# First-layer operands turned through memory by 32x32 blocks instead of on TensorE

## The edit

- "xn" of chunks 0 to 22 and "u" of chunks 1, 3 to 5, 7 to 11, 13 to 17 and 19 to 24 are no longer turned by TensorE. The chunk is stored to a scratch in memory, loaded back in eight transfers whose runs are 32 elements, so that each 32x32 block stands where it belongs, and VectorE's `transpose`, which turns 32x32 blocks in place, writes it to the ring's bank. TensorE goes on turning the others: "u" of chunks 0, 2, 6, 12 and 18, "xn" of chunks 23 and 24.
- For those "u" chunks the mix is made at place 0 of the step before, and their tokens are loaded at place 8 of the step before that; the store is at place 2, the load back at place 8. "xn" is stored at place 15 and loaded back at place 1 of the next step.
- Rounding and splitting of turned operands comes one or two places later on ScalarE and VectorE.
- The two weight matrices of block one are loaded later in the first sequence, and VectorE rounds and splits them (ScalarE and GpSimd did).

```diff
+
+
+def mixed_late(c):
+    return c == 2 or (c < CHUNKS - 1 and c % PER_BATCH == 0)
+
+
+def mixed_early(c):
+    return c < CHUNKS and not mixed_late(c)
+
+
 def count_entries():
 
     order = [("u", 0, k) for k in range(KB)]
@@ -158,13 +168,26 @@
 
     order = [("mix", 0, i) for i in range(2)]
     for t in range(CHUNKS + 1):
+        order += [("mix", t + 1, i) for i in range(2) if mixed_early(t + 1) and 2 * i < tiles(t + 1)]
         order += [("a", t, i) for i in range(2) if t < CHUNKS and 2 * i < tiles(t)]
-        order += [("mix", t + 1, i) for i in range(2) if t + 1 < CHUNKS and 2 * i < tiles(t + 1)]
+        order += [("mix", t + 1, i) for i in range(2) if mixed_late(t + 1) and 2 * i < tiles(t + 1)]
         order += [("b", t - 1, i) for i in range(2) if t and 2 * i < tiles(t - 1)]
     return {e: n for n, e in enumerate(order)}
 
 
...
+
+
+def by_memory(x, c):
+    return c < CHUNKS - 2 if x == "x" else c > 0 and mixed_early(c)
+
+
+def stored_earlier(x, c):
+    return sum(by_memory(x, k) for k in range(c))
+
+
+TURN = {e[:2]: n for n, e in enumerate(e for e in ENTRY if e[0] in "ux" and e[2] == 0 and by_memory(*e[:2]))}
 
...
+    turn_scr = {x: nc.dram_tensor(f"{x}_scr", [CHUNK, D], F32).ap() for x in "ux"}
...
-        xn = mem.sb("xn", [128, NT, D])
+        xn, blocks = mem.sb("xn", [128, NT, D]), mem.sb("blocks", [128, KB, CHUNK])
...
                         load_f(2)
-                    if i == 7:
-                        sp.wait_ge(tail_cleared, 2)
-                        load_raw(0)
-                    if i == 9:
-                        load_raw(1)
+                sp.wait_ge(tail_cleared, 2)
+                load_raw(0)
                 sp.dma_start(v_raw[:], V).then_inc(v_loaded, 16)
                 sp.dma_start(gains[:], gain.rearrange("(k p) -> p k", p=128), allow_slow_non_contiguous=True).then_inc(gains_loaded, 16)
                 all_stored(2 * PAIRS)
                 for i in range(A_IN):
                     load_c(i)
+                    if i == 2:
+                        load_raw(1)
                 for i in range(PAIRS):
                     n = 2 * PAIRS + i
                     if i + A_IN < PAIRS:
...
 
+            def store_turn(x, c):
+
+                n = tiles(c)
+                if x == "u":
+                    sp.wait_ge(pair_taken, SUM["mix", c, n // 2 - 1] + 1)
+                else:
+                    sp.wait_ge(xn_ready, NT * c + n)
+                earlier = [k for k in range(c) if by_memory(x, k)]
+                if earlier:
+                    sp.wait_ge(blocks_taken, KB * (TURN[x, earlier[-1]] + 1))
+                source = tokens[c % 4] if x == "u" else xn
+                sp.dma_start(turn_scr[x][0:n * 128].rearrange("(i p) d -> p i d", p=128), source[:, 0:n, :]).then_inc(turn_stored[x], 16)
+
+            def load_blocks(x, c):
+
+                n, w = TURN[x, c], tiles(c) * 128
+                sp.wait_ge(turn_stored[x], 16 * (stored_earlier(x, c) + 1))
+                wait(sp, blocks_taken, KB * n)
+                for k in range(KB):
+                    for a in range(4):
+                        column = 128 * k + 32 * a
+                        sp.dma_start(blocks[32 * a:32 * a + 32, k, 0:w].rearrange("r (b c) -> r b c", c=32),
+                                     turn_scr[x][0:w, column:column + 32].rearrange("(b r) c -> r b c", r=32)).then_inc(blocks_loaded, 16)
+
             def load_late(m):
                 matrix, k = ((w1_b, KB), (w2_b, M))[m]
                 wait(sp, late_split, M * m)
@@ -513,6 +563,7 @@
 
             first_batch()
             load_tokens(0)
+            load_tokens(1)
             sp.wait_ge(matrix_split, 8)
...
                     c = t + 1
-                    first_of_batch = c % PER_BATCH == 0 and c < CHUNKS - 1
-                    if c < CHUNKS and p == (7 if first_of_batch else 4 if c == 2 else 1):
-                        if first_of_batch:
-                            all_out_stored(3 * PAIRS * (c // PER_BATCH))
+                    if mixed_early(c + 1) and p == 8:
+                        load_tokens(c + 1)
+                    if mixed_late(c) and p == 7:
                         if c == 2:
                             sp.wait_ge(late_split, 2 * M)
+                        else:
+                            all_out_stored(3 * PAIRS * (c // PER_BATCH))
                         load_tokens(c)
+                    if t and p == 1 and by_memory("x", t - 1):
+                        load_blocks("x", t - 1)
+                    if mixed_early(c) and p == 2:
+                        store_turn("u", c)
+                    if mixed_early(c) and p == 8:
+                        load_blocks("u", c)
+                    if by_memory("x", t) and p == PLACES - 1:
+                        store_turn("x", t)
                     if t and p == PLACES - 1:
                         store_tokens(t - 1)
...
                 for i in range(PAIRS):
                     n = PAIRS + i
-                    if i >= PAIRS - 8:
-                        m, k = divmod(i - PAIRS + 8, 4)
-                        act.wait_ge(raw_loaded[m], 16)
-                        act.activation(piece(m, k, 0), raw[m][:, k * 512:(k + 1) * 512].rearrange("p (m d) -> p m d", d=D),
-                                       ACT.Copy).then_inc(matrix_rounded, 1)
...
                     transform(g + p)
-                if t:
-                    round_turned("x", t - 1)
                 for i in range(4):
+                    if t and i == 2:
+                        round_turned("x", t - 1)
                     sums_out(g + 4 + i)
                     transform(g + 4 + i)
...
                     transform(g + 8 + p)
-                if t + 1 < CHUNKS:
-                    round_turned("u", t + 1)
                 for i in range(4):
+                    if t + 1 < CHUNKS and i == 1:
+                        round_turned("u", t + 1)
                     if t < CHUNKS and i == 1:
...
+            def split_piece(n):
+                m, k = divmod(n, 4)
+                source = raw[m][:, k * 512:(k + 1) * 512].rearrange("p (m d) -> p m d", d=D)
+                dve.wait_ge(raw_loaded[m], 16)
+                dve.tensor_copy(piece(m, k, 0), source).then_inc(matrix_rounded, 1)
+                dve.wait_ge(matrix_rounded, n + 1)
+                dve.tensor_tensor(piece(m, k, 1), source, piece(m, k, 0).bitcast(F32), ALU.subtract).then_inc(matrix_split, 1)
+
...
                                       ALU.subtract).then_inc(c_split, 1)
+                    if i % 2:
+                        split_piece(i // 2)
+                split_piece(7)
                 lower = slice(2 * RANK, 4 * RANK)
                 for k in range(PER_BATCH):
                     dve.wait_ge(v_rounded, k + 1)
...
 
+            def turn(x, c):
+                w = tiles(c) * 128
+                dve.wait_ge(blocks_loaded, 16 * 4 * KB * (TURN[x, c] + 1))
+                for k in range(KB):
+                    e = ENTRY[x, c, k]
+                    wait(dve, lo_done, e - 3)
+                    dve.transpose(ring[e % 4][:, 0:w], blocks[:, k, 0:w]).then_inc(filled, 1)
+                    dve.wait_ge(filled, e + 1)
+                    dve.sem_inc(blocks_taken, 1)
+
             def rest_of_turned(x, c):
                 w = tiles(c) * 128
+                if by_memory(x, c):
+                    turn(x, c)
                 for k in range(KB):
                     e = ENTRY[x, c, k]
                     dve.wait_ge(hi_done, e + 1)
@@ -918,7 +986,9 @@
                 dve.wait_ge(newton, 5 * c + 4)
                 dve.tensor_tensor(inv[:, 0:n], inv[:, 0:n], tmp[:, 0:n], ALU.mult).then_inc(newton, 1)
                 dve.wait_ge(newton, 5 * c + 5)
-                if c:
+                if c and by_memory("x", c - 1):
+                    dve.wait_ge(turn_stored["x"], 16 * stored_earlier("x", c))
+                elif c:
                     dve.wait_ge(filled, ENTRY["x", c - 1, KB - 1] + 1)
                 for i in range(n):
                     dve.tensor_scalar(xn[:, i, :], tokens[c % 4][:, i, :], moments[:, i, 0:1], inv[:, i:i + 1],
...
                         rest_of_hidden("a", t, 2 * p + 1)
+                    if mixed_early(t + 1) and p == 0:
+                        mix(t + 1)
                     transform(g + p)
-                if t:
-                    rest_of_turned("x", t - 1)
                 for i in range(4):
+                    if t and i == 2:
+                        rest_of_turned("x", t - 1)
                     if t < CHUNKS and i % 2 and i < tiles(t):
                         take_first(t, i // 2)
                     if t == 0:
...
                         rest_of_hidden("b", t - 1, 2 * p + 1)
-                    if t + 1 < CHUNKS and p == 2:
+                    if mixed_late(t + 1) and p == 2:
                         mix(t + 1)
                     transform(g + 8 + p)
-                if t + 1 < CHUNKS:
-                    rest_of_turned("u", t + 1)
```

(14 more changed lines are left out.)

## The computation

```python
X = np.fft.rfft(x, axis=1)
x = np.fft.irfft(X * (filt_r + 1j * filt_i)[None], n=3136, axis=1)
# first block; U is [3136, 32], V is [32, 3136], w_ch1 [256, 1024], w_ch2 [1024, 256]
h = x.transpose(0, 2, 1) @ U @ V
u = x + h.transpose(0, 2, 1)
x = u + np.maximum(u @ w_ch1, 0.0) @ w_ch2
# second block
mu, var = np.mean(x, -1, keepdims=True), np.var(x, -1, keepdims=True)
xn = (x - mu) / np.sqrt(var + 1e-06) * g_ln
out = x + np.maximum(xn @ w2_ch1, 0.0) @ w2_ch2
```

## Baseline

| | before |
|---|---|
| median of 3 runs | 1457.87 us (1456.59 to 1457.94) |
| profiled execution, time | 1459.38 us |
| its span in the profile | 1457.6 us |
| TensorE matmul busy | 1396.4 us, 96% (8784 instructions) |
| TensorE weight load busy | 1230.0 us, 84% |
| VectorE busy | 752.3 us, 52% |
| ScalarE busy | 517.6 us, 36% |
| GpSimd busy | 354.9 us, 24% |
| moved by DMA | 134.76 MB in 85841 packets, mean 92 GB/s |
| chain of work that ended last | TensorE 92%, DMA 4%, VectorE 1%, ScalarE 1% |

### Profiler output for the unedited kernel

One profiled execution on the slowest core, in us unless ns is written; L12 is line 12 of the kernel. 1 busy time (PEld: TensorE's weight loads), 2 busy tenths in 40 slices (PEclk: granted clock), 3 DMA queues, 4 the chain that ended last, 5 costly groups with the idle time before them and its releaser, 6 DMA issues.

```text
span 1457.6 us, 21817 instructions
## 1 busy us (share of the span) xinstructions
PE 1396.4 (96%) x8784; PEld 1230.0 (84%) x8784; DVE 752.3 (52%) x1385; ACT 517.6 (36%) x943; POOL 354.9 (24%) x286
## 2 busy tenths in 40 slices
PE   6568899999999999999999999999999999999998
PEld 2345689998888898998888899998888989898997
DVE  2644577764334468664344458674344444444443
ACT  2135444433334424433434434433432222223122
POOL 2340435541222244441212144541210000000000
PEclk9767999999999999999999999999999999999999
DMA  9965544322333233322233332423220000000000
GB/s 263 253 181 189 149 128 130 89 86 93 96 99 121 85 111 106 99 81 92 83 99 105 108 110 85 121 74 99 83 68 30 1 30 30 29 1 30 23 16 22
DMA packets 85841, 134.76 MB, mean 92 GB/s; under 512 B 10497, under 2 KB 51333, under 8 KB 85597
## 3 DMA queue, kind: packets, MB, share of 16 engines
q1 hardware_dynamic: 80588, 126.94, 29.4%
q10 hardware_dynamic: 5152, 6.42, 1.4%
HBM read 81.95 MB, written 51.38 MB: 91 GB/s over the span
## 4 chain that ended last, share of the span: by engine, by line
PE 92%; DMA 4%; DVE 1%; ACT 1%; issue 1%; SPq 0%; POOL 0%; ACTq 0%; DVEq 0%
PE all_bank L104 16%; PE all_bank L105 15%; PE all_bank L106 15%; PE all_bank L1112 13%; PE all_bank L1113 13%; PE all_bank L1114 13%; PE all_bank L1089 3%; DMA pre_in<-a_scr 2%; DMA a_scr<-pre_out 1%; PE all_bank L1128 1%; PE all_bank L1025 1%; PE all_bank L1024 1%; PE all_bank L990 1%; PE all_bank L1012 1%; PE all_bank L998 1%
## 5 line engine op out<-in xcount | busy, mean ns | idle before, releaser
L1112 PE MATMUL all_bank<-all_w_parts,all_hidden_hi 128*128 128x256 f32 x1568 | 444.6, 284 | 0.0
L1113 PE MATMUL all_bank<-all_w_parts,all_hidden_lo 128*128 128x256 f32 x1568 | 440.5, 281 | 0.0
L1114 PE MATMUL all_bank<-all_w_parts,all_hidden_hi 128*128 128x256 f32 x1568 | 440.2, 281 | 0.0
L669 ACT ACTIVATE all_hidden_hi<-all_bank 128x512 fp32r<-128x512 f32 (+1 forms) x400 | 235.8, 590 | 533.9 <-PE all_bank L106 533.7
L879 DVE SCALAR_TENSOR_TENSOR all_hidden_lo<-all_bank,all_hidden_hi 128x512 fp32r<-128x512 f32 (+1 forms) x400 | 270.2, 680 | 293.3 <-ACT all_hidden_hi L669 292.3
L104 PE MATMUL all_bank<-all_turned_lo,all_w_parts 128*128 128x512 f32 (+1 forms) x800 | 313.8, 392 | 2.5 <-DVE all_turned_lo L873 2.5
L105 PE MATMUL all_bank<-all_turned_hi,all_w_parts 128*128 128x512 f32 (+1 forms) x800 | 313.3, 392 | 0.0
L106 PE MATMUL all_bank<-all_turned_hi,all_w_parts 128*128 128x512 f32 (+1 forms) x800 | 313.0, 391 | 0.0
L1112 PEld LDWEIGHTS all_bank<-all_w_parts,all_hidden_hi 128*128 128x128 f32 x1568 | 295.4, 188 | 1.3 <-issue 0.3
L1113 PEld LDWEIGHTS all_bank<-all_w_parts,all_hidden_lo 128*128 128x128 f32 x1568 | 295.7, 189 | 0.8
L1114 PEld LDWEIGHTS all_bank<-all_w_parts,all_hidden_hi 128*128 128x128 f32 x1568 | 295.6, 189 | 0.0
(11 more groups left out here) (110 smaller groups left out, 1413.5 us busy)
## 6 DMA issues: line engine op xcount, KB each, us to landing
all_chunks<-tokens_scr SPq DMA_DIRECT2D x24, 512.0 KB, 4.5
out_y<-all_chunks SPq DMA_DIRECT2D x24, 512.0 KB, 3.0
all_in<-in_x SPq DMA_DIRECT2D x42, 224.0 KB, 3.2
a_scr<-all_out SPq DMA_DIRECT2D x42, 224.0 KB, 2.2
all_in<-a_scr SPq DMA_DIRECT2D x42, 224.0 KB, 3.5
c_scr<-all_out SPq DMA_DIRECT2D x42, 224.0 KB, 2.6
all_in<-c_scr SPq DMA_DIRECT2D x42, 224.0 KB, 3.3
tokens_scr<-all_out SPq DMA_DIRECT2D x42, 224.0 KB, 2.2
```

The costliest lines, as they stand in the source:

```text
L669: act.activation(hidden_hi[:, m, 0:w], ring[e % 4][:, 0:w], ACT.Relu).then_inc(hi_done, 1)
L1112: pe.matmul(to, hidden_hi[:, m, token], lo, start=m == 0, stop=False)
L1113: pe.matmul(to, hidden_lo[:, m, token], hi, start=False, stop=False)
L1114: done = pe.matmul(to, hidden_hi[:, m, token], hi, start=False, stop=m == M - 1)
```

## Forecast, written ahead of the run

The prediction took TensorE to bound the kernel from 300 us on. From 1458 us it took 36 for turns, added 5 for queueing and bursts, and took 1 for the start: 1426 us, range 1415 to 1450.

## On the chip

The edit saved 1.6% of the run time.

| | before | after |
|---|---|---|
| median of 5 runs | 1457.87 us (1456.59 to 1459.22) | 1435.61 us (1433.59 to 1437.64) |
| ratio | | 0.9844, 95% interval 0.9833 to 0.9855 |
| span of the profiled execution | 1457.6 us | 1435.8 us |

What follows compares the result with a forecast made beforehand.

Steps and rivals of the forecast that it cites:

- A turn costs TensorE 0.106 us, so 340 of them are 36 us: On TensorE, both blocks: 340 of 392 turns go at 0.106 us each, taking 36 us off the end.
- Small packets are cheaper than the mean of 85 ns, so the loads fit: In the DMA queue: 128-byte packets were assumed to cost less than the mean 85 ns, so block loads finish in time.
- the bound from the rows: In the DMA queue: at the mean of 85 ns a packet, one chunk's eight block loads take at most 22 us.
- VectorE has room for the turns: On VectorE: 86 block turns of about 0.65 us each, 56 us, fit its idle time.
- 5 us for the queueing and VectorE's bursts: Allowance of 5 us lost: the transform's input loads queue behind the block loads, and VectorE's bursts get longer.
- The weights loaded later bring 1 us: At the start: two 1 MB loads move to a stage with DMA engines 75% busy, VectorE rounds and splits; 1 us gained.
- The way to 1487 us: Small packets cost the mean, loads stall 43 turned operands 1.5 us each, 65 us in all; slower given 0.12.
- their 15 us: Time from a chunk's block loads to its turn: 5 of a step's 16 places, 15 us.

## Afterwards

### Why the prediction was right, and where its sum was off

The kernel became 22.3 us faster (ratio 0.9844, interval 0.9833 to 0.9855), and the main cause is that 340 of the 392 turns left TensorE, which was the bound: it was busy 96% of the time and hardly waited. The forecast was 1426 us, in the right direction and with its range holding the time, but it promised 32 us.

- **A turn costs TensorE 0.106 us, so 340 of them are 36 us: right.** With every turn made twice the kernel before took 42.2 us more in its profiled span, 0.108 us for each of 392 (0.111 by the middle of the kernel alone). A steady late step lost 1.76 us with 16 turns gone and gained 1.75 us with 16 added. The duration in a row, 272 ns, would have been the wrong price: the turns overlap, and the distance from one start to the next is what a turn costs. The Trainium skill, "TensorE: Matmul & The Clock Gate", Part 4: PE-mode transpose, gives a 128x128 transpose of bf16 about 275 ns in one kernel; the trace agrees with that as a duration, here of float32.
- **Small packets are cheaper than the mean of 85 ns, so the loads fit: right, by far.** The prediction assumed this without a row that showed it. With the block loads left out for all but the first two operands, the queue's time showed 13 ns a packet of 128 bytes, 3.5 us for one operand's loads where the bound from the rows allowed 22. From the end of step 1 to that of step 23 the kernel took 1132.2 us without them and 1132.1 with them. Halving the pieces to 64 bytes doubled the packets at about 10 ns each, and cost 0.6 us there and 3.7 us before the end of step 1. The Trainium skill, "DMA: Bandwidth & Descriptors", Why small descriptors are slow (HBM only), says that each packet has a fixed part besides its bytes; the trace agrees in that half the bytes took 10 of 13 ns.
- **VectorE has room for the turns: right.** 86 block turns at 715 ns, its busy time up from 752 to 818 us; the middle lost only 3.3 us, in six gaps of TensorE behind VectorE or behind ScalarE that waited for VectorE; moving the mix one place took two of them away and 1.8 us. Its room is smaller than the 40 to 45% of the rows say: from 500 to 640 us it was busy 71% before and 76% after.
- **5 us for the queueing and VectorE's bursts: this is the term that was wrong.** It came to about 16 us. Against the 36.7 us of the turns stand 8.7 us between the first mix and the end of step 1 (the stretch grew by 6.9 and should have shrunk by 1.7), 3.3 us in the middle and 4.5 us in the tail. By TensorE's own time some 11 us of this are waits (5.5, 3.2 and 2.7) and 5 us are matmuls that took longer at the lower of TensorE's two clocks, 1.2 for 2.4 GHz (3.1 in the start, 1.8 in the tail). The prediction had no term for TensorE's granted clock falling; its rows of the main loop showed 1.00 and came from stretches where it stayed there.
- **What the term overlooked** is that engines run in order and that rounding and splitting were moved later. In step 0 the operand of chunk 1 came behind VectorE's wait for the late weights (those of block two, loaded and split during this step), 9 us long; with no block loads in that step it was 5.4, with twice the packets 13.6. There the transform also stores an output at nearly every place, and ScalarE waited for a free buffer. With chunk 1 turned by TensorE that stretch shrank by 5.6 us, with its operand ahead of the late weights on VectorE and ScalarE by 3.6 us, and with the two groups of transfers swapped in the queue by nothing. At the end TensorE waited 2.76 us for an operand that it had turned itself and then ran 3.4 us at half speed; with the old places for such operands the tail fell from 55.8 to 51.3 us, that of the kernel before. The later places were in the diff: a program point that two places later stands behind something else.
- **The weights loaded later bring 1 us: not contradicted.** Alone they gave 0.9981 (0.9968 to 0.9993), between 1.0 and 4.7 us, and a profiled span 0.7 us shorter; with the turns they could not be told from none (0.9844 without them, 0.9844 and 0.9853 with them).
- **The way to 1487 us (loads that cost the mean of 85 ns a packet, miss their 15 us and stall TensorE at each of 43 operands)** did not happen in the middle at all: the gaps there are the same with the loads left out. What came nearest was in step 0, a stall of a few us.

The sum by what was measured: 36.7 - 8.7 - 3.3 - 4.5 + 1.5 (first mix earlier in the profiled pair, within what executions differ by) = 21.7 us, the difference of the two spans (21.8 by the pages' rounded figures). A version with chunk 1 turned by TensorE, the old places for what TensorE turns and the mix one place later took 1426.36 us, ratio 0.9773 (0.9753 to 0.9793). What stays open: in step 0, what share of the 5.5 us of waits comes from the stores behind the block loads and what share from VectorE's order; and why, once chunk 1 was on TensorE, the old places made that stretch 1.7 us longer (0.6 of it idle time, the rest at a lower clock that lasted 17.1 us for 13.7).

### What to carry to other kernels

When work is taken off the engine that bounds the kernel, the steady steps pay it back at the distance between starts; look for the loss in the first step, where one-off loads share the queue, and in the last, where a short chunk leaves no work to hide a later program point behind. When a consumer is moved later in an in-order program, list what now stands ahead of it in every step, not only in the typical one. And move only the consumers that need it: here the operands that TensorE still turned had nothing to gain from the later places.

### What was not expected of the hardware

- By the queue's busy time a packet of 128 bytes took 13 ns of a DMA engine and one of 64 bytes about 10 ns (the queue was busy 50.6% of 16 x 1435.3 us with 64-byte pieces and 35.1% of 16 x 1433.5 us without the loads, a difference of 3570 us for 350,720 packets), where the mean packet before, of 1.6 KB, took 85 ns.
- In the first step, where TensorE waited at several places both before and after, the granted clock was at its lower level for 6.8 us before (in two pieces) and for 20.5 us after, from 172.9 us on, ahead of the 3.16 us wait; TensorE was busy 10.6 of the 20.3 us looked at. The 2.76 us wait near the end was followed by matmuls of 0.63 us for 0.39. From 360 to 1340 us, with 3.2 us of idle time in all after the change and none before, it stayed at 1.00, with the turns taken away or made twice.
